# A decayed linear recurrence in chunks: one square of scores per chunk, or two diagonal half squares

**Trace summary.** The page is one execution under the profiler, slowest core; times in us unless marked ns, Lnnn a source line. Parts: engine busy times, 40 slices in busy tenths (PEclk is TensorE's granted clock), DMA queues, the critical chain, the costliest instruction groups (busy, mean ns, idle before and its releaser), DMA issues. The chain is left out here.

```text
span 621.4 us, 11965 instructions
## 1 busy us (share of the span) xinstructions
PE 571.0 (92%) x4633; PEld 504.0 (81%) x4633; DVE 429.5 (69%) x759; ACT 357.5 (58%) x820; POOL 105.6 (17%) x142
## 2 busy tenths in 40 slices
PE   1799898998999999999999988998999899989887
PEld 1588777787999999999999987787888788878665
DVE  6989999968567656766767835666756575656653
ACT  2557778865556655665677545644554455453541
POOL 1412222101000000000000002422332233222330
PEclk9999999969999999999999998999999999999989
DMA  8729999233600040040030040200020000001002
GB/s 360 265 57 210 264 252 249 98 113 77 180 0 1 9 145 1 1 152 0 0 120 33 1 153 1 77 1 27 27 102 1 26 34 20 1 26 39 14 1 77
DMA packets 22280, 49.96 MB, mean 80 GB/s; under 512 B 6908, under 2 KB 14484, under 8 KB 21332
## 3 DMA queue, kind: packets, MB, share of 16 engines
q1 hardware_dynamic: 22228, 49.24, 26.3%
HBM read 35.08 MB, written 14.16 MB: 79 GB/s over the span
## 5 line engine op out<-in xcount | busy, mean ns | idle before, releaser
L1218 POOL TENSOR_SCALAR att_a<-att_a,att_rden,att_gate 128x128 f32<-128x128 f32 (+5 forms) x96 | 73.2, 772 | 378.8 <-DVE att_rden L1387 378.8
L1265 ACT ACTIVATE att_a<-att_ps,att_nmax 128x128 f32<-128x128 f32 (+5 forms) x96 | 60.0, 630 | 80.1 <-DVE att_nmax L1380 60.2
L969 DVE SCALAR_TENSOR_TENSOR hid_cv<-hid_h,hidw_conv_sb,hid_cv 128x768 f32<-128x768 f32 x64 | 64.9, 1015 | 6.3 <-ACT hid_cv L894 5.2
L73 PE MATMUL hid_ps<-hidw_x_lo,hidw_w_hi 128*128 128x384 f32 x192 | 65.4, 341 | 2.9 <-DVEq L275 1.9
L73 PE MATMUL hid_ps<-hid_g_lo,hidw_w_hi 128*128 128x384 f32 x192 | 65.3, 340 | 1.5 <-DVE hid_g_lo L979 1.4
L74 PE MATMUL hid_ps<-hidw_x_hi,hidw_w_lo 128*128 128x384 f32 x192 | 64.9, 338 | 0.0
L75 PE MATMUL hid_ps<-hidw_x_hi,hidw_w_hi 128*128 128x384 f32 x192 | 64.8, 338 | 0.0
L74 PE MATMUL hid_ps<-hid_g_hi,hidw_w_lo 128*128 128x384 f32 x192 | 64.5, 336 | 0.0
L75 PE MATMUL hid_ps<-hid_g_hi,hidw_w_hi 128*128 128x384 f32 x192 | 64.5, 336 | 0.0
L1380 DVE TENSOR_REDUCE att_nmax<-att_ps 128x1 f32<-128x128 f32 (+5 forms) x96 | 55.2, 616 | 12.4 <-PE att_ps L1491 11.5
L491 ACT ACTIVATE rec_a_t<-rec_ident,rec_bon 128x128 f32<-128x128 f32 x192 | 58.6, 390 | 0.7
(11 more groups left out here) (177 smaller groups left out, 1346.5 us busy)
## 6 DMA issues: line engine op xcount, KB each, us to landing
rec_kr<-in_kr_img SPq DMA_DIRECT2D x4, 1536.0 KB, 12.8
rec_v_n<-in_v_img SPq DMA_DIRECT2D x8, 576.0 KB, 11.0
rec_kr<-in_kr_img SPq DMA_DIRECT2D x8, 576.0 KB, 10.3
x_features<-rec_x_p SPq DMA_DIRECT2D x16, 288.0 KB, 7.9
hidw_x_t<-x_features SPq DMA_DIRECT2D x12, 384.0 KB, 5.2
z_features<-hid_z_t SPq DMA_DIRECT2D x4, 1152.0 KB, 5.2
raw<-z_features SPq DMA_DIRECT2D x12, 384.0 KB, 4.0
out_y<-att_o_sb SPq DMA_DIRECT2D x24, 192.0 KB, 1.9
```

Of the source, the lines that this page charges most:

```text
L73: nc.tensor.matmul(dst, xh, yl, start=start, stop=False, skip_group_check=True)
L969: V.scalar_tensor_tensor(out=cv[:, f % 2, :], in0=h[:, f % 2, 2 * side:2 * side + S], scalar=conv_sb[:, 2 * NF * side + f % NF:2 * NF * si ...
L1218: G.tensor_scalar(probs, probs, rden[:, t % STEPS, e:e + 1], gate[:, b % 2, 2 * ep + e, i:i + 1], ALU.mult, ALU.mult).then_inc(a_scaled, 1)
L1265: A.activation(a[:, t % NA, e, 0:n], ps[:, start:start + n], ACT.Exp, bias=nmax[:, t % STEPS, e:e + 1], accum_out=den[:, t % STEPS, e:e + ...
```

**Starting point.**

- time, median of 3 runs: 620.12 us (617.75 to 620.82)
- profiled execution, its own time: 623.09 us
- its span: 621.4 us
- TensorE matmul busy: 571.0 us (92%)
- TensorE weight load busy: 504.0 us (81%)
- VectorE busy: 429.5 us (69%)
- ScalarE busy: 357.5 us (58%)

**Computes.**

```python
# r, k, v, w: (4, 8, 768, 48), u: (8, 48)
state = zeros((B, H, D, D))
for t in range(S):
    kt, vt, rt, wt = k[:, :, t], v[:, :, t], r[:, :, t], w[:, :, t]
    cur = einsum('bhd,bhe->bhde', u[None] * kt, vt)
    y[:, :, t] = einsum('bhd,bhde->bhe', rt, state + cur)
    state = wt[:, :, :, None] * state + einsum('bhd,bhe->bhde', kt, vt)
```

**Patch.** A chunk is taken as two halves of 64 tokens. Only the scores of tokens within the same half are made and masked. The chunk's state sum is made in two steps: the lower half of the tokens is added to the old state, ScalarE copies that middle state to `mid`, and the upper half is added behind it. The first half of the outputs reads the old state, the second half reads `mid`. The banks of the scores are no longer alternated, the outputs use two banks for each chunk, and the last chunk of a batch, which had no gather before, now has the lower one.

```diff
+    HALF = P // 2
+    LOWER, UPPER = slice(0, HALF), slice(HALF, P)
...
...
         k_s = sb("k_s", [P, 2, NP, P])
         bon_t = sb("bon_t", [P, HT])
         bon = sb("bon", [P, 2, CH, H])
-        a_t = sb("a_t", [P, NA, 2, NP, P])
+        a_t = sb("a_t", [P, NA, 2, NP, HALF])
         st = sb("st", [P, 2, F // 2 + 16])
+        mid = sb("mid", [P, 2, F // 2 + 16])
         x_p = sb("x_p", [P, 2, NP, HT])
 
         def slots(name, n):
...
 
         def hands_on(i):
             return i % C < C - 1
+
+        score_banks = ps[:, 0:2 * 512].rearrange("p (o n) -> p o n", o=2)[:, :, 0:NP * HALF]
+
+        def y_banks(i):
+
+            return [bank[2 + 2 * (i % 2) + half] for half in range(2)]
 
         def kr_loads(slot, n):
 
...
             pool.wait_ge(c_ready, 2)
             G.tensor_copy(rows_of[:].rearrange("p (n o) -> p n o", o=2),
                           ident[:].rearrange("p (n o) -> p n o", o=32)[:, :, 0:2]).then_inc(c_ready, 1)
+            made = 5
+            for half in (LOWER, UPPER):
+                pool.wait_ge(c_ready, made)
+                G.tensor_copy(ident_h[half], ident[half, half]).then_inc(c_ready, 1)
+                pool.wait_ge(c_ready, made + 1)
+                G.tensor_copy(later_h[half], later[half, half].unsqueeze(1).broadcast_to([HALF, H, HALF])).then_inc(c_ready, 1)
+                made += 2
+            pool.wait_ge(c_ready, made)
 
             for hb in range(1, NB):
                 s2, s3 = hb % 2, hb % NKR
...
                 A.activation(k_sc[:, :, 0], e_lo[:, s2, :, 1:HG + 1], ACT.Copy).then_inc(ends_copied, 1)
 
             def take_ks(i):
-                j = step(i)
-                act.wait_ge(ks_psum, j + 1)
-                if j >= 2:
-                    act.wait_ge(kv_psum, j - 1)
-                A.activation(k_s[:, j % 2, :, 0:P - 16], bank[6][:, 0:KS].rearrange("p (n f) -> p n f", n=NP),
+                act.wait_ge(ks_psum, i + 1)
+                if i >= 2:
+                    if hands_on(i - 2):
+                        act.wait_ge(kv_psum, step(i - 2) + 1)
+                    else:
+                        act.wait_ge(kv_lower, i - 1)
+                A.activation(k_s[:, i % 2, :, 0:P - 16], bank[6][:, 0:KS].rearrange("p (n f) -> p n f", n=NP),
                              ACT.Copy).then_inc(ks_ready, 1)
+
+            def take_mid(i):
+
+                act.wait_ge(kv_lower, i + 1)
+                if i >= 2:
+                    act.wait_ge(y_psum, i - 1)
+                A.activation(mid[:, i % 2, 0:F // 2], bank[7][:, 0:NP * D], ACT.Copy).then_inc(mid_ready, 1)
 
             def take_bonus_t(hb):
                 act.wait_ge(bont_psum, hb + 1)
                 if hb >= 1:
                     act.wait_ge(bon_psum, hb)
-                A.activation(bon_t[:], bank[4 + (bonus_at(hb) + 1) % 2][:, 0:HT], ACT.Copy).then_inc(bont_ready, 1)
+                A.activation(bon_t[:], y_banks(bonus_at(hb) + 1)[1][:, 0:HT], ACT.Copy).then_inc(bont_ready, 1)
 
             def take_bonus(hb):
                 act.wait_ge(bon_psum, hb + 1)
                 if hb >= 1:
-                    act.wait_ge(ks_psum, step(CH * hb - 1) + hands_on(CH * hb - 1))
+                    act.wait_ge(ks_psum, CH * hb)
                 if hb >= 2:
                     act.wait_ge(diag_ready, H * CH * (hb - 1))
                 A.activation(bon[:, hb % 2], bank[6][:, KS:KS + CH * H].rearrange("p (c h) -> p c h", h=H),
...
                     act.wait_ge(y_psum, i - NA + 1)
                 act.wait_ge(bon_ready, hb + 1)
                 for h in range(H):
-                    A.activation(a_t[:, i % NA, h % 2, h // 2], ident[:], ACT.Copy,
+                    A.activation(a_t[:, i % NA, h % 2, h // 2], ident_h[:], ACT.Copy,
                                  scale=bon[:, hb % 2, c, h:h + 1]).then_inc(diag_ready, 1)
 
             def take_y(i):
...
                 act.wait_ge(y_psum, i + 1)
                 if hb >= 2 and i % CH == 0:
                     act.wait_ge(x_stored[hb % 2], 32 * (hb // 2))
-                A.activation(x_p[:, hb % 2, :, P * (i % CH):P * (i % CH + 1)],
-                             bank[4 + i % 2].rearrange("p (n s) -> p n s", s=P), ACT.Copy).then_inc(y_taken, 1)
+                first = 512 * (2 + 2 * (i % 2))
+                A.activation(x_p[:, hb % 2, :, P * (i % CH):P * (i % CH + 1)].rearrange("p n (two s) -> p two n s", two=2),
+                             ps[:, first:first + 2 * 512].rearrange("p (two n s) -> p two n s", two=2, s=HALF)[:, :, 0:NP],
+                             ACT.Copy).then_inc(y_taken, 1)
 
             copy_ends(0)
-            act.wait_ge(c_ready, 5)
+            act.wait_ge(c_ready, 9)
             take_bonus_t(0)
             take_bonus(0)
             own(0)
             take_ks(0)
             own(1)
             for i in range(N):
-                if i + 1 < N and hands_on(i + 1):
+                take_mid(i)
+                if i + 1 < N:
                     take_ks(i + 1)
                 if i == 0:
                     copy_ends(1)
...
 
             def mask(i):
                 dve.wait_ge(diag_ready, H * i + H)
-                for odd in range(2):
-                    dve.wait_ge(a_psum, 2 * i + odd + 1)
-                    V.copy_predicated(a_t[:, i % NA, odd], later[:].bitcast(U32).unsqueeze(1).broadcast_to([P, NP, P]),
-                                      bank[2 * (i % 2) + odd].rearrange("p (n s) -> p n s", s=P)).then_inc(a_ready, 1)
+                dve.wait_ge(a_psum, i + 1)
+                V.copy_predicated(a_t[:, i % NA].rearrange("p o n s -> p o (n s)"),
+                                  later_h[:].bitcast(U32).rearrange("p (o n) s -> p o (n s)", o=2),
+                                  score_banks).then_inc(a_ready, 1)
 
             def advance(i):
 
...
 
             def scores(i):
                 hb, c = divmod(i, CH)
-                cols = slice(P * c, P * (c + 1))
                 k_f, r_f = kr[:, hb % NKR, 0], kr[:, hb % NKR, 1]
                 if c == 0:
                     pe.wait_ge(k_ready, 2 * hb + 2)
                     pe.wait_ge(r_ready, 2 * hb + 2)
-                if i >= 2:
-                    pe.wait_ge(a_ready, 2 * (i - 1))
+                if i >= 1:
+                    pe.wait_ge(a_ready, i)
                 for n in range(NP):
-                    for odd in range(2):
-                        at = slice(64 * odd, 64 * odd + D)
-                        m = mm(bank[2 * (i % 2) + odd][:, P * n:P * (n + 1)], k_f[at, n, cols], r_f[at, n, cols],
-                               start=True, stop=True, skip_group_check=True)
-                        if n == NP - 1:
-                            m.then_inc(a_psum, 1)
+                    for half in (LOWER, UPPER):
+                        tokens = slice(P * c + half.start, P * c + half.stop)
+                        for odd in range(2):
+                            at = slice(64 * odd, 64 * odd + D)
+                            m = mm(bank[odd][half, HALF * n:HALF * (n + 1)], k_f[at, n, tokens], r_f[at, n, tokens],
+                                   start=True, stop=True, skip_group_check=True)
+                m.then_inc(a_psum, 1)
 
             def turn_k(i):
                 hb, c = divmod(i, CH)
                 if c == 0:
                     pe.wait_ge(k_ready, 2 * hb + 2)
                 if i >= 1:
-                    pe.wait_ge(ks_ready, step(i))
+                    pe.wait_ge(ks_ready, i)
                 pe.wait_ge(bon_ready, turned_bonus(i))
                 for n in range(NP):
                     m = nc.tensor.transpose(bank[6][:, (P - 16) * n:(P - 16) * (n + 1)],
...
             def bonus_t(hb):
 
                 i = bonus_at(hb)
-                dst = bank[4 + (i + 1) % 2]
+                dst = y_banks(i + 1)[1]
                 pe.wait_ge(rk_ready, rk_pieces(hb))
                 if i >= 1:
                     pe.wait_ge(y_taken, i)
...
                            stop=(c == CH - 1), skip_group_check=True)
                 m.then_inc(bon_psum, 1)
 
-            def gather(i):
+            def gather(i, half):
+
+                hb, c = divmod(i, CH)
+                for h in range(H):
+                    at = 64 * (h % 2)
+                    m = mm(bank[7][at:at + 64, D * (h // 2):D * (h // 2 + 1)], k_s[half, i % 2, h // 2, at:at + 64],
+                           v_n[half, hb % 2, F * c + D * h:F * c + D * (h + 1)],
+                           start=(half == LOWER and i % C == 0 and h < 2), stop=(h >= H - 2), skip_group_check=True)
+                return m
+
+            def gather_lower(i):
                 hb, c = divmod(i, CH)
                 if c == 0:
                     pe.wait_ge(ld_v[hb % 2], 16 * (hb // 2 + 1))
-                j = step(i)
-                pe.wait_ge(ks_ready, j + 1)
-                if j >= 1:
-                    pe.wait_ge(st_ready, j)
+                pe.wait_ge(ks_ready, i + 1)
+                if i % C > 0:
+                    pe.wait_ge(st_ready, step(i))
```

(93 more changed lines are left out.)

**Forecast.** VectorE and TensorE were taken to share the limit, with TensorE deciding. Its work per chunk summed to 0, plus 4 us for last chunks, against some 8 us of idle time closed: about -4 us, so 616 us, 80% range 605 to 630.

**Outcome.** The changed kernel takes 655.22 us (median of 4 runs, 647.66 to 660.38) against 620.38 us before (median of 4). The profiled execution took 652.02 us, with a span of 650.3 us; its mean granted clock is 0.942, against 0.983 before.

What follows compares the result with a forecast made beforehand.

Steps and rivals of the forecast that it cites:

- some 4 us of transposes and half gathers: Last chunks of the four batches: they now need transposes and half a gather, +4 us in all.
- VectorE and TensorE shared the limit: Between 30 and 150 us: in the middle stretch VectorE is busy 19.78 of 20 us, TensorE 17.06.
- the savings on VectorE: One masked copy of 718 ns per chunk goes, 17 us; ScalarE even: diagonal copies -12 us, middle state copies +9 us.
- -0.7 + 0.1 + 0.6 = 0 per chunk: TensorE, us per chunk: scores and own part together -0.7, state part +0.1, doubled gather +0.6.
- 25 to 30 ns a record: Scores and own part in four quadrants: 32 records a chunk, about 0.9 us against 1.3 and 1.2.
- +4 us of work against some 8 us of idle time closed: TensorE, whole recurrence: 4 us added by the batches' last chunks, some 8 us of idle time closed, about -4 us.
- the new chain mostly hides behind the lower state part: The sequence gather, copy, gather, advance in a chunk was to be mostly covered by the lower state part's matmuls.
- a floor of 38 ns a record: Slower path: all four doubled groups pay 38 ns or more, TensorE about 0.9 us more per chunk; slower had chance 0.28.
- its 632 us: Kernel time forecast if all four doubled matmul groups pay 38 ns or more a record.

**Why the prediction was wrong.**

The forecast was 616 us, 605 to 630, and faster; the kernel takes 655 us and is 4.6% slower.

The main cause: TensorE stands still because its own instructions arrive late. The change doubles four groups of matmuls, TensorE's program grows from 4,633 to 6,193 pairs of weight load and matmul, and the 16 KB packets that carry it, one for some 126 pairs, come late while bursts of loads and stores keep the DMA engines full. The profile shows it as issue gaps (TensorE waits for nothing that the profile names) of up to 6.9 us. Every one of them ends 1.3 to 1.5 us after such a packet has landed, and they lie whole multiples of 125.6 matmul records apart, where one packet's instructions are used up. It is shown by experiment: the kernel before with its matmuls cut in two and nothing else changed took 636.7 us (2.1% slower), and 620.0 us, no loss, when the loads beside it were cut. The changed kernel's ratio fell from 1.046 to 1.013 with the same loads cut: some 3.4% of the 4.6%, about 21 us, go with the loads. No engine waited for loaded data between 30 and 170 us, so the loads acted by the room they take. That the packets queue behind the data is inferred: the trace shows when a packet moves, not when it was asked for.

The second cause: the middle state. With cut loads the changed kernel was still 1.3% slower than the kernel before, and without the middle state (both halves reading the state at the chunk's start, the gather in one step) its ratio was 0.9987. So 1.4%, about 9 us, is the middle state; with full loads leaving it out gave 1.6% (ratio 1.0299 against 1.0461). It was not mainly the wait for the copy: without the middle state TensorE's idle time in the recurrence was larger, 17.8 against 13.6 us, and its busy time 11.1 us smaller. A chunk without gaps and at full clock shows why: the two half gathers take about 0.5 us each there, one whole gather in the kernel before 0.55 us. Over the 20 chunks that have both halves that is 20 x 0.45 = 9 us, by this estimate. With the next scores moved in front of the upper half gather, the wait for the copy fell from 4.2 to 0.2 us, and the kernel was slower by 3%, with full loads and with cut ones.

The clock adds to both. The same count over the recurrence, from 30 us to TensorE's last matmul of it, in one profiled execution of each kernel:

| kernel | end, us | TensorE busy, us | idle, us | mean clock |
|---|---|---|---|---|
| before | 150.9 | 113.8 | 7.1 | 0.96 |
| before, matmuls cut in two | 161.7 | 117.5 | 14.2 | 0.88 |
| before, cut loads | 147.2 | 110.0 | 7.2 | 0.96 |
| before, matmuls cut in two, cut loads | 147.3 | 110.2 | 7.1 | 0.96 |
| before, four gaps put in | 172.2 | 120.6 | 21.6 | 0.86 |
| changed | 176.4 | 122.5 | 23.9 | 0.80 |
| changed, cut loads | 158.2 | 114.6 | 13.6 | 0.88 |
| changed, next scores moved up, cut loads | 173.7 | 133.0 | 10.7 | 0.81 |
| changed, no middle state, cut loads | 151.3 | 103.5 | 17.8 | 0.90 |

Of the 25.5 us that the changed recurrence is longer, 16.8 us are idle time and 8.7 us slower work. At full clock a chunk became 0.5 us shorter, 10 us over 20 chunks, less some 4 us of transposes and half gathers (the forecast's figure) that the last chunk of each batch took on. So, by this estimate, the lower clock took about 15 us: the 6 us of work saved and 8.7 us more. After the long gaps the granted clock is 0.50, the 1.2 GHz level, and from 102 to 126 us it was so without a break. In the kernel before with four gaps put in, TensorE's busy time rose by 6.8 us with the same instructions, for 14.5 us more of idle time.

Point by point:

- That VectorE and TensorE shared the limit was right, and so were the savings on VectorE (mask 32.0 to 17.4 us) and ScalarE (diagonal 58.6 to 48.3 us). They were worth nothing, as VectorE and ScalarE then sat idle behind TensorE's gaps.
- The forecast took TensorE's work as equal, "-0.7 + 0.1 + 0.6 = 0 per chunk", which was pessimistic. In a chunk without gaps and at full clock it was 3.99 us against 4.49, so -0.5 us. The four quadrants worked better than assumed (25 to 30 ns a record): the 32 records of the own part, from 90.70 us to the next group's start at 91.44, come to about 23 ns each.
- The step that failed is the sum, "+4 us of work against some 8 us of idle time closed". It took the time of TensorE as the array's work plus visible waits. It had no term for the delivery of a program a third larger in all and nearly twice as large in the recurrence, and none for the clock after a gap. In its place the runs showed 16.8 us more of idle time, as much as its issue gaps grew (from 1.4 to 19.1 us, all behind late packets), and about 15 us (the estimate above) lost to the lower clock.
- That "the new chain mostly hides behind the lower state part" held for the copy: TensorE waited for it four times, 4.2 us in all, in the full kernel, and 5.5 us with cut loads. What was missed is that the middle state's price, about 9 us, lies for the most part in TensorE's own work and the clock.
- The path named for the slower side, a floor of 38 ns a record, was not the one taken, although a slower outcome had a chance of 0.28. Its sum is off as well: four groups of 32 records at 38 ns are 4.9 us a chunk, against 1.3 + 1.2 + 1.2 + 0.7 = 4.4 us before, so 0.4 us more and not 0.9, and its 632 us should have been lower. A slowdown by many small matmuls was seen, but put down to the array.

What stays open: spreading the loads over a block gave 648.5 us with intervals that overlap the change's, and the kernel before became 0.5% slower by it, so no cure was found. Making the scores as full squares again, 16 records fewer a chunk, took 669.6 us, and mixes more work with fewer records. With cut loads the changed kernel still had 6.2 us of short issue gaps, so its packets are at times late even on DMA engines that are mostly idle. Cutting the loads also moved the weight loads of the next stage to the start and let the kernel compute on stale data, which was not tested apart; the kernel before lost and gained nothing by both (ratio 0.9971). No version with full loads beat the kernel before.

**What to carry to other kernels.**

Count instructions as traffic: cutting matmuls into smaller ones that run side by side makes the program longer and uses it up faster, so look at the instruction queue's packets, at "issue" among TensorE's waits and at the DMA share beside them before pricing the array. Price a gap of several us on TensorE with the clock after it, not by its length alone: compare its busy time and its idle time with the kernel before. When a recurrence is cut into more steps, look at what the extra matmuls of a step take as well as at the copy between them; here a wait for the copy was nearly removed by reordering, and the kernel became slower.

**What the runs showed of the hardware.**

A packet of TensorE's instructions is 16 KB and takes 0.9 to 1.6 us by its own record. An issue gap of TensorE ended 1.2 to 1.7 us after one had landed, in all kernels of this case that had such gaps, and the gaps came whole multiples of some 125.6 matmul records, each with its weight load, apart. In a chunk without gaps and at full clock, quadrants of 64 x 64 brought a record down to about 23 ns, where the gather on two column groups in the kernel before had 34 ns (16 records from 140.10 to 140.65 us). The Trainium skill ("TensorE: Matmul & The Clock Gate", section "Part 3: Packing small matmuls — row/col tiling") says that tiles of the array at different positions overlap, and the trace agrees.

The clock was slow to come back after the gap that ended at 100.10 us. Two short gaps followed, 0.9 us up to 107.77 us and 0.5 us up to 113.47 us. Then TensorE was busy all of the stretch from 114 to 126 us, without a gap, and the clock stayed at the lower level for the whole of it:

```profile
114.00:126.00 12.00, 12.00 (x236) 11.33 (x234) 6.54 (x10) 6.84 (x22) 2.54 (x2) 0.50 0.80 189
```

After the gap that ended at 54.95 us it came back within about 7 us:

```profile
54.90:61.50 6.60, 6.54 (x134) 6.11 (x134) 0.81 (x2) 2.87 (x11) 1.28 (x1) 0.50 0.30 63
61.50:66.00 4.50, 4.50 (x130) 3.42 (x128) 4.28 (x9) 3.03 (x10) 0.00 (x0) 1.00 0.01 4
```

Why the one took 7 us and the other over 20 was not tested.
